# Causal mask by a VectorE addition in PSUM instead of a third product, in a fused attention, experts and channel-mix kernel

## The edit

- Experts: the third product of the diagonal block, its identity and its bfloat16 operands go. VectorE adds a float32 triangle of 2^100 to the diagonal block (128 columns) in PSUM, waits for its own addition, and takes the minimum as before.
- Start: the first q and k are issued ahead of the hash matrix on both queues; VectorE does the first low split ahead of the negations of the hash matrix.
- Last pair of attention: GpSimd widens the reciprocals (two operations), TensorE transposes them in two groups of three (at tiles 2 and 3), ScalarE copies each half from PSUM. The round trip through DRAM goes for this pair; the other pairs keep it.

```diff
             wvg_raw = prob_all[:, :, :, :].rearrange("p b a n -> p (b a n)")[:, 0:VGW]
             probT = [[sb(f"probT{n}{h}", [P, NT, S], F32) for h in range(2)] for n in range(2)]
+            rinv_w = v_nat[0][:, :, :, :].rearrange("p a t d -> p (a t d)").rearrange("p (t h d) -> p t h d", t=NT, h=2)
             rinv_rows = sb("rinv_rows", [2 * NT, P], F32)
...
             def spread_at(p):
 
-                return () if p < 1 else (2,)
+                return () if p < 1 else (2, 3) if p == PAIRS else (2,)
 
...
                     sp.wait_ge(lo_done, n_split(p, h, i))
                     sp.dma_start(klm_[low], lo_[low]).then_inc(operands_moved[n], 16)
-                    if h == 0 and mixes_in(p):
+                    if h == 0 and by_rows(p):
                         put_rows(p, i)
...
                     sp.dma_start(klm_[bit].rearrange("r (c n) -> r c n", c=NQ), apart[2 * NB:4 * NB]).then_inc(bits_moved[n], 16)
 
+                sp.dma_start(qk[0][0:D, :], q_d[0]).then_inc(qk_loaded[0], 16)
                 sp.wait_ge(hash_zeroed, 1)
                 sp.dma_start(hash_f[0:D, 0:NB], proj).then_inc(hash_loaded, 16)
-                sp.dma_start(qk[0][0:D, :], q_d[0]).then_inc(qk_loaded[0], 16)
                 load_qk(1, 1)
...
                         if prepares_in(p, h):
                             move(p, h, i)
-                        if h == 0 and mixes_in(p):
-                            if p == PAIRS:
-                                put_rows(p, i)
+                        if h == 0 and by_rows(p):
                             widen(p, i)
...
                 pool.memset(ones[:, :], 1.0).then_inc(const_ready, 1)
 
+                pool.wait_ge(rinv_ready, n_den(PAIRS, 1))
+                for h in range(2):
+                    pool.tensor_tensor(rinv_w[:, :, h, :], ones[:, :].unsqueeze(1).broadcast_to([P, NT, D]),
+                                       rinv[h].unsqueeze(2).broadcast_to([P, NT, D]), ALU.mult).then_inc(last_wide, 1)
+
             def pe_part(pe):
...
                 def turn_rinv(p, n, i):
 
+                    if p == PAIRS:
+                        pe.wait_ge(last_wide, 2)
+                        wait_side(pe, p, ("R", n), i)
+                        for j in range(HT):
+                            ins = pe.transpose(side[:, j * P:(j + 1) * P],
+                                               rinv_w[:, n * HT + j, :, :].rearrange("p h d -> p (h d)"), ident[:, :])
+                        ins.then_inc(side_filled, 1)
+                        return
                     pe.wait_ge(rinv_ready, n_den(p, 1, i))
...
                 run_steps(pe, step)
 
-                pe.wait_ge(rows_ready, n_R(PAIRS, 0))
+                pe.wait_ge(last_rinv_b, 2)
                 pe.wait_ge(w_lo, 2)
...
 
                     act.wait_ge(side_filled, n_side(p, ("R", n), i))
+                    if p == PAIRS:
+                        act.copy(rinv_b[:, cols(n)], side[:, 0:HALF]).then_inc(last_rinv_b, 1)
+                        return
                     if p > 1:
...
                         act.copy(hi_, x).then_inc(w_hi, 1)
 
+                act.dma_start(qk[0][D:P, :], k_d[0]).then_inc(qk_loaded[0], 16)
                 act.wait_ge(hash_zeroed, 1)
                 act.dma_start(hash_f[D:P, 3 * NB:4 * NB], proj).then_inc(hash_loaded, 16)
-                act.dma_start(qk[0][D:P, :], k_d[0]).then_inc(qk_loaded[0], 16)
                 act.wait_ge(scale_ready, 2)
...
 
                     dve.wait_ge(mixed_done, n_half(p, half, i))
-                    dve.wait_ge(rinv_b_loaded, n_wide(p, 1, i))
+                    if p == PAIRS:
+                        dve.wait_ge(last_rinv_b, half + 1)
+                    else:
+                        dve.wait_ge(rinv_b_loaded, n_wide(p, 1, i))
                     dst = xT[:, bass.ds(i * 2 + (p - 1), 1), 1 + half * HALF:1 + (half + 1) * HALF].rearrange("d c s -> d (c s)")
...
                     dve.memset(thr[c * QD:c * QD + NB, :], TINY).then_inc(bit_const, 1)
                 dve.wait_ge(scale_ready, 2)
+                split_lo_part(-1, 1, 0)
                 dve.wait_ge(hash_loaded, 32)
                 dve.tensor_scalar(hash_f[0:D, NB:2 * NB], hash_f[0:D, 0:NB], -1.0, None, ALU.mult).then_inc(hash_ready, 1)
                 dve.tensor_scalar(hash_f[D:P, 2 * NB:3 * NB], hash_f[D:P, 3 * NB:4 * NB], -1.0, None,
                                   ALU.mult).then_inc(hash_ready, 1)
-                split_lo_part(-1, 1, 0)
                 dve.wait_ge(bit_const, 2 + 3 * NQ)
...
             y_h = sb("y_h", [P, EC, S], F32R)
             y_l = sb("y_l", [P, EC, S], F32R)
-            later = sb("later", [P, P], BF16)
-            identb = sb("identb", [P, P], BF16)
+            later = sb("later", [P, P], F32)
             e_smin = sb("e_smin", [P, 2, 1], F32)
...
                 pool.wait_ge(x_stored, X_STORED)
                 pool.memset(later[:, :], 0.0).then_inc(e_tmp, 1)
-                pool.memset(identb[:, :], 0.0).then_inc(e_tmp, 1)
                 pool.memset(g_beats[:, :, :, :], 0.0).then_inc(e_const, 1)
-                pool.wait_ge(e_tmp, 2)
-                pool.affine_select(out=identb[:, :], in_=identb[:, :], compare_op=ALU.not_equal, fill=1.0, base=0,
-                                   pattern=[[-1, P]], channel_multiplier=1).then_inc(e_const, 1)
-
+                pool.wait_ge(e_tmp, 1)
                 pool.affine_select(out=later[:, :], in_=later[:, :], compare_op=ALU.is_ge, fill=BIG, base=0,
...
                 def score_tile(g, s):
                     h, t = divmod(s, NT)
-                    if (g, s) == (0, 0):
-                        pe.wait_ge(e_const, 3)
                     if t == 0:
...
                     for a, b in spans:
                         o = flat(s % 2)[:, a:b]
-                        mine = a <= t * P < b
                         pe.matmul(o, e_qq[h][:, w], e_kk[h][:, a:b], start=True, stop=False)
-                        ins = pe.matmul(o, e_qq[h][:, w], e_lo[h][:, a:b], start=False, stop=not mine)
-                        if mine:
-                            ins = pe.matmul(flat(s % 2)[:, w], identb[:, :], later[:, :], start=False, stop=True)
+                        ins = pe.matmul(o, e_qq[h][:, w], e_lo[h][:, a:b], start=False, stop=True)
                     ins.then_inc(e_scored, 1)
...
 
                     dve.wait_ge(vg_kept, NT * (b + 1))
-                    dve.wait_ge(e_const, 3)
+                    dve.wait_ge(e_const, 2)
                     L = vg[b][:, :, E * D:VG]
...
                             n = (s % NT + 1) * P
                             dve.wait_ge(e_scored, c_slot(g, s))
+                            if (g, s) == (0, 0):
+                                dve.wait_ge(e_const, 2)
+                            own = flat(s % 2)[:, n - P:n]
+                            dve.tensor_tensor(own, own, later[:, :], ALU.add).then_inc(e_masked, 1)
+                            dve.wait_ge(e_masked, c_slot(g, s))
                             dve.tensor_reduce(e_smin[:, s % 2, :], flat(s % 2)[:, 0:n], AX.X, ALU.min).then_inc(e_min, 1)
```

More of the change, by code:

```diff
@@ L250, in attention @@
             rows_out = sem("rows_out")
+            last_wide = sem("last_wide")
+            last_rinv_b = sem("last_rinv_b")
             rinv_b_loaded = sem("rinv_b_loaded")
@@ L281, in mixes_in, with by_rows @@
                 return p >= 1
+            def by_rows(p):
+                return mixes_in(p) and p < PAIRS
             def prepares_in(p, h):
@@ L320, in attention @@
             n_slot = per_step(lambda p: list(range(SLOTS)) if scores_in(p) else [])
-            n_R = per_step(lambda p: [0] if mixes_in(p) else [])
+            n_R = per_step(lambda p: [0] if by_rows(p) else [])
             n_half = per_step(lambda p: [0, 1] if mixes_in(p) else [])
-            n_rows = per_step(lambda p: ["out"] if mixes_in(p) else [], by=16)
-            n_wide = per_step(lambda p: [0, 1] if mixes_in(p) else [], by=16)
+            n_rows = per_step(lambda p: ["out"] if by_rows(p) else [], by=16)
+            n_wide = per_step(lambda p: [0, 1] if by_rows(p) else [], by=16)
             rinv_d = nc.dram_tensor("rinv_rows_d", [2 * NT, P], F32, kind="Internal").ap()
@@ L347, in wait_side @@
                     pe.wait_ge(bits_done, n_bit(p2, c2[1], i))
+                elif by_rows(p2):
+                    pe.wait_ge(rows_ready, n_R(p2, 0, i))
                 else:
-                    pe.wait_ge(rows_ready, n_R(p2, 0, i))
+                    pe.wait_ge(last_rinv_b, c2[1] + 1)
             def wait_turned(eng, p, s, half, i):
@@ L813, in expert_mixture @@
             e_tmp = sem("e_tmp")
+            e_masked = sem("e_masked")
             x_hi = sem("x_hi")
```

## The computation

```python
# 1: attention within hash buckets
q_bucket = sum((q @ proj > 0) * powers); k_bucket = sum((k @ proj > 0) * powers)   # 6 bits
scores = where(q_bucket == k_bucket, (q @ k.T) / 8, -1e9)
attn = softmax(scores); x = attn @ v                        # heads side by side: 512 columns

# 2: for each expert e: causal attention over all tokens, weighted by a top-2 gate
logits = x @ w_gate                                         # softmax over the two largest
q, k, v = x @ wq[e], x @ wk[e], x @ wv[e]
scores = where(triu(ones(S, S), 1), -1e9, (q @ k.T) / 8)
out += gate[..., e] * (softmax(scores) @ v @ wo[e])

# 3: channel mix
xk, xr = mu * out + (1 - mu) * out_shifted_by_one_token
y = sigmoid(xr @ w_r) * (relu(xk @ w_k) ** 2 @ w_v)
```

## Baseline

| | before |
|---|---|
| median of 3 runs | 557.95 us (557.71 to 559.05) |
| profiled execution, its own time | 560.67 us |
| span of the profile | 558.9 us |
| TensorE (PE) busy | 537.4 us, 96% of the span |
| VectorE (DVE) busy | 379.2 us, 68% |
| ScalarE (ACT) busy | 337.9 us, 60% |
| GpSimd (POOL) busy | 17.5 us, 3% |
| chain that ended last, by engine | PE 71%, DVE 12%, ACT 7%, DMA 4%, issue 4% |
| mean granted TensorE clock | 0.994 |

### One profiled run, no edit

How to read it: one execution, slowest core, us unless ns; L and a number is a source line. 1 busy time by engine, 2 the same in 40 slices (tenths; PEclk the granted TensorE clock), 3 DMA queues, 4 the chain that set the end, 5 groups by cost and what they waited for, 6 DMA issues and landing times.

```text
span 558.9 us, 9681 instructions
## 1 busy us (share of the span) xinstructions
PE 537.4 (96%) x3288; PEld 430.0 (77%) x3288; DVE 379.2 (68%) x786; ACT 337.9 (60%) x729; POOL 17.5 (3%) x32
## 2 busy tenths in 40 slices
PE   5889999999999999989999999989999999999997
PEld 4767766777777777669877888758978978988986
DVE  3687867777777777652655347577889994992581
ACT  2687768787777777834676555666755750830420
POOL 2000000000000000000040101010100000000000
PEclk9799999999999999999999999999999999999999
DMA  5745545555555545035222331204221001001001
GB/s 145 191 123 130 154 128 139 139 141 137 146 135 148 134 122 169 2 106 109 61 57 57 92 77 23 57 2 139 87 76 38 20 1 44 13 2 56 1 1 56
DMA packets 27090, 48.37 MB, mean 87 GB/s; under 512 B 4432, under 2 KB 12208, under 8 KB 26928
## 3 DMA queue, kind: packets, MB, share of 16 engines
q1 hardware_dynamic: 26656, 47.13, 32.1%
q10 hardware_dynamic: 400, 0.79, 0.6%
HBM read 21.12 MB, written 4.77 MB: 46 GB/s over the span
## 4 chain that ended last, share of the span: by engine, by line
PE 71%; DVE 12%; ACT 7%; DMA 4%; issue 4%; SPq 1%; DVEq 0%; ACTq 0%; POOL 0%; POOLq 0%
PE mixed L556 10%; PE turned L536 9%; PE score L523 8%; PE score L1523 6%; PE score L524 5%; PE score L1043 5%; PE mixed L1523 5%; PE side L1523 4%; PE turned L1523 3%; PE mixed L1043 3%; PE mixed L1150 2%; PE turned L1125 2%; PE side L1043 2%; PE score L1110 2%; DVE sq L1653 2%
## 5 line engine op out<-in xcount | busy, mean ns | idle before, releaser
L704 DVE TENSOR_REDUCE smin<-score 128x1 f32<-128x768 f32 x96 | 91.7, 955 | 33.5 <-PE score L524 30.2
L618 ACT ACTIVATE prob<-score,sbias,ssc 128x768 f32<-128x768 f32 x96 | 95.4, 994 | 17.2 <-DVE sbias L707 14.7
L632 ACT COPY probT<-turned 128x384 f32<-128x384 f32 x144 | 63.7, 477 | 35.6 <-PE turned L536 35.4
L523 PE MATMUL score<-arena 128*128 128x384 f32 x192 | 75.7, 394 | 6.4 <-ACT prob L618 3.6
L536 PE MATMUL turned<-ident,prob 128*128 128x128 f32 x576 | 79.2, 274 | 0.9 <-ACT probT L632 0.9
L536 PEld LDWEIGHTS turned<-ident,prob 128*128 128x128 f32 x576 | 68.9, 141 | 5.7 <-issue 1.7
L556 PE MATMUL mixed<-probT,v_nat 128*64 128x384 f32 x360 | 67.8, 498 | 0.0
L523 PEld LDWEIGHTS score<-arena 128*128 128x128 f32 x192 | 36.8, 192 | 37.9 <-issue 30.4
L524 PE MATMUL score<-arena 128*128 128x384 f32 x192 | 66.0, 344 | 0.0
L1349 DVE TENSOR_REDUCE e_smin<-score 128x1 f32<-128x128 f32 (+5 forms) x48 | 29.4, 618 | 18.3 <-PE score L1113 18.3
L1667 DVE RECIPROCAL res<-res 128x512 f32<-128x512 f32 x12 | 40.2, 3353 | 0.4
(11 more groups left out here) (164 smaller groups left out, 1037.1 us busy)
## 6 DMA issues: line engine op xcount, KB each, us to landing
arena<-arena SPq DMA_DIRECT2D x45, 192.0 KB, 3.3
arena<-early SPq DMA_DIRECT2D x32, 192.0 KB, 3.4
early<-early SPq DMA_DIRECT2D x32, 192.0 KB, 3.0
qk<-in_qT_dram SPq DMA_DIRECT2D x16, 192.0 KB, 3.7
v_nat<-in_v_dram SPq DMA_DIRECT2D x8, 384.0 KB, 3.2
rinv_b<-rinv_rows_d SPq DMA_DIRECT2D x16, 192.0 KB, 3.4
out_dram<-res SPq DMA_DIRECT2D x12, 256.0 KB, 2.0
qk<-in_kT_dram SPq DMA_DIRECT2D x15, 192.0 KB, 3.8
```

The costliest lines, as they stand in the source:

```text
L523: pe.matmul(o, qhl[h][:, w], khh[h][:, cols(n)], start=True, stop=False)
L618: act.activation(prob[s % 2][:, :, :], score[s % 2][:, :, 0:HALF], ACT.Exp, bias=sbias[:, s % 2, :], scale=ssc[:, s % 2, :], accum_out=ssu ...
L632: act.copy(*turned_copy(p, s, half)).then_inc(probT_act, 1)
L704: dve.tensor_reduce(smin[:, b, :], score[b][:, :, 0:HALF], AX.XY, ALU.min).then_inc(min_ready, 1)
```

## Timing with the edit

Run time stayed within half a per cent, up by 0.31%.

| | before | changed |
|---|---|---|
| median, 8 runs each | 558.29 us (557.63 to 559.67) | 560.01 us (559.59 to 561.12) |
| ratio to before | | 1.0031, 95% interval 1.0019 to 1.0044 |
| span of the profile | 558.9 us | 558.2 us |
| profiled execution, its own time | 560.67 us | 560.04 us |

The change makes the kernel slower by 0.31%, 1.7 us. The profiled execution of before is a long one (560.67 against a median of 558.29 us): TensorE had half its clock (0.50 to 0.69 granted) from 14 to 22 us of it. So spans mislead here by some 2 us, and stretches that begin later are compared instead.

A forecast was written before the change was run, and what follows sets the result against it. TensorE was taken to bound the kernel (busy 96% of the span, 71% of the chain of waits). Experts 0.4 and end of attention 0.7 gained, start 0.2 lost: 0.9 us less, 557.1 us, range 554.8 to 559.6.

The forecast's parts named there:

- Experts, what the addition takes back: Expert score tiles: 10 to 12 wait for the exponential, each 0.25 us longer net, 2.5 to 3.0 us back.
- Experts, the product: Expert score tiles: each of 48 loses one TensorE product, estimated at 0.075 us, 3.6 us in all if nothing waits.
- The way to the other side: Experts: the addition makes most tight tiles wait (some 24 at 0.25 us), time about 560.2 us; slower given chance 0.23.
- VectorE has room: Experts: VectorE can take an added 128-column addition per tile, though it stands in score, minimum, exponential, next score.
- The addition's own price: Experts, VectorE: the 128-column addition takes 0.28 us per tile, about 0.32 with the hand-over.
- End of attention: Last weights' split: TensorE's 1.68 us idle goes, against GpSimd's widening (some 0.6 exposed) and more transposes (about 0.4); 0.7 gained.
- Start: Kernel start: q, k loads leave 0.6 us earlier, but the low split delays sign flips, hashing and bits; 0.2 us lost.

## Review

### Why the prediction was wrong

The forecast was 557.1 us, a small gain from a sum of three terms (experts 0.4, end of attention 0.7, start -0.2); the kernel took 560.01 us, above the range, which ended at 559.6, and was 1.7 us slower than the kernel before in place of 0.9 faster. The main cause: VectorE's addition of the mask puts 0.32 us between score and minimum, and so ahead of the exponential, in tiles where TensorE has nothing else to do meanwhile. With the product put back in all tiles, and the new start and end of attention kept, the kernel took 557.9 us, 2.1 less (2.7 by the ratios to the kernel before, 0.9983 against 1.0031); with the addition kept only in 20 tiles where TensorE has filler, and the product in the other 28, it took 556.5.

- **Experts, what the addition takes back: the step that failed.** The prediction let the lost products save 3.6 us and the addition take back 2.5 to 3.0 in longer waits for the exponential (10 to 12 tiles, 0.25 us each), with some 0.3 for delayed copies. In the traces TensorE's busy time fell by 2.46 us and its idle time rose by 4.78 (4.98 to 9.76): 2.3 us lost in place of 0.4 gained. Of its waits that the trace names, those of score products for the exponential grew by 2.5 us (1.7 to 4.2). That is the forecast amount, but by luck: 6 products waited in place of 4, not 10 to 12, and for longer (up to 1.3 us, before 0.7). What the sum had at some 0.3 came to 2.1 us: waits for VectorE's copies of transposed probabilities ahead of transposes (none before, then 1.1 us), for the spread reciprocals (0.4, then 1.0) and smaller ones. In the stretch that lost most, the chain that ended last runs from tile to tile through addition, minimum and exponential (10 additions, 2.46 us on it), so the delays add up there before TensorE shows them in a few long waits; a count of tiles at 0.25 us each does not hold that.
- **Experts, the product: the price about right, the saving too high.** 0.075 us each was an estimate on top of a distance of 0.06 between starts. The lost product shortens the way from the second score product to the transposes by 0.067 us, 3.2 in all; the extra for the switch of operand types is shown by no run. But only 32 of the 48 products lay on the chain that ended last, 2.28 us; the other 16 were not on it. TensorE's busy time fell by 2.46.
- **The way to the other side: near in time, not in its working.** The prediction named 560.2 us as the time if most of the tight tiles wait (24 at 0.25 us, 6 us, against 2.7 saved elsewhere). 560.01 was measured, but 6 less 2.7 is 3.3 us more, which from 557.95 gives 561.2; and 6 score products waited and 14 additions lay on the chain, not 24.
- **"VectorE has room": true and beside the point.** VectorE was 68% busy and is 70%. The same load put behind the minimum, with the product in place, cost 0.9 us (558.85 against 557.9); 0.5 us of it shows as waits of TensorE for VectorE's copies of transposed probabilities. So of the 4.8 us by which TensorE's idle time rose about 0.9 is load, and about 3.9, the rest, is delay ahead of the minimum; the split is an estimate, since the load was measured with the product present. The Trainium skill, in "PSUM — Partial Sum Buffer", section Engine vs sequencer instructions, calls VectorE's queue a strict FIFO; the 0.9 us agrees.
- **The addition's own price: right.** The prediction had 0.28 us, 0.32 with the hand-over; it took 0.29 us by the trace (median 290 ns), and 0.32 to the start of the minimum. The Trainium skill, in "VectorE: DVE Perf Modes", section on the TRN2 errata, has (N+151)/0.96 ns for a float32 addition of N columns; for 128 that is an estimate of 291 ns, and this trace agrees, with one operand in PSUM.
- **End of attention: right in kind, half the size.** The prediction let the idle 1.68 us ahead of the last weights' product go, against 1.0 for GpSimd's widening and five more transposes: 0.7 gained. The idle time went, as the load of these weights left 3.6 us earlier behind the last minimum (4.08 in place of 7.65 us). But from the last minimum of attention to the end of the weighing it took 12.29 us (228.41 to 240.70) in place of 10.76 (231.08 to 241.84): 1.5 later, not 1.0. Waiting for GpSimd and the first three transposes put the first weighing 0.9 us later (1.82 us after the start of the transposes ahead, before 0.92), and the second group came 0.48 us ahead of the next. To the first product with the weights of v it is 14.44 us in place of 14.74: 0.3 gained, not 0.7.
- **Start: the wrong sign, though small.** It was forecast to lose 0.2 us as the hash bits would come later. They did (they leave for DRAM 0.3 us later in the changed kernel), but their way there took under 2.2 us in place of 3.62, and the first score product came 0.86 us earlier. With the new start alone the kernel took 558.03 us against 558.59, ratio 0.9980 to 1.0001: a gain of about 0.5 us that the interval does not quite secure. That the way got shorter because the three copies of the high parts had been issued 0.9 us earlier, and were out of it, is argued, not shown. Start and end of attention together are secured, by the run with the product put back: ratio 0.9973 to 0.9993.

### What to carry to other kernels

Moving a small operation from a full engine to one with room pays only where the operation's result is not awaited: look not at the receiver's busy share but at the loop it joins (here score, minimum, exponential, the score two tiles on, with two buffers). Here the stretch in which the full engine was never idle took the delay, and those that already showed idle time did not. Count the instructions on the chain that ended last, both those that go and those that take the delay, and not only the waits: here 32 products (2.28 us) went and 14 additions (3.60 us) came, which gives the sign of the loss, though not its size (2.3 us between the traces). The choice can be made tile by tile: the addition in the 20 tiles with filler and the product in the 28 without took 556.5 us, when the product everywhere took 557.9 and the addition everywhere 560.0.

### What was not expected

- A product of 128 columns in bfloat16 between float32 products cost TensorE 0.067 us here, though its record lasts 0.23 us: the records overlap, and the distances between starts give the price. The fall of the busy time, 2.46 us or 0.051 for each of 48, gives less.
- A DMA of a small tile to DRAM took 3.62 us before and about 2 us when it was issued 0.3 to 0.5 us later.
- TensorE had half its clock for some microseconds early on: 0.50 to 0.69 granted from 14 to 22 us in the profile of before, after TensorE had stood still from 11.7 to 14.3 us, and 0.51 to 0.63 from 8 to 12 us in that of the changed kernel, after it had stood still from 5.0 to 7.2 us, where it fell on the filler transposes (26 took 3.93 us, before 3.06). The profile of the new start alone prints 1.00 throughout, yet eight hash products took 0.87 us in it at 7.1 and at 9.4 us, as in the changed kernel at half the clock (0.53 at full), so it was slow there too. Of 29 executions of the kernel before, 5 had a mean granted clock of 0.993 or 0.994 and took 559.4 to 560.0 us; of the 50 executions with the new start none had less than 0.996. So the new start may spare the kernel the later fall; no run shows that it does, nor why.
